# Attention rows and router logits of a token tile from one set of matmuls

**Profiler page.** The page is one execution under the profiler, slowest core; times in us unless marked ns, Lnnn a source line. Parts: engine busy times, 40 slices in busy tenths (PEclk is TensorE's granted clock), DMA queues, the critical chain, the costliest instruction groups (busy, mean ns, idle before and its releaser), DMA issues.

```text
span 367.0 us, 7006 instructions
## 1 busy us (share of the span) xinstructions
PE 354.4 (97%) x2672; PEld 321.1 (87%) x2672; DVE 230.5 (63%) x501; ACT 174.8 (48%) x297; POOL 69.2 (19%) x65
## 2 busy tenths in 40 slices
PE   8999999979999999999999999999999799999997
PEld 7877888868998989989899898998989698899986
DVE  6665888875573581835718457285460499998920
ACT  1232455422263563735728356174542399657422
POOL 4326679775000000000000000000002730000000
PEclk9998999978999999999999999999999899999999
DMA  7999997437309378394783846936101740101112
GB/s 222 420 415 405 400 396 274 150 105 254 125 4 349 125 271 283 114 324 139 255 311 114 293 164 222 335 129 229 59 19 57 202 129 0 59 29 59 58 40 103
DMA packets 30761, 70.11 MB, mean 191 GB/s; under 512 B 2320, under 2 KB 2832, under 8 KB 30224
## 3 DMA queue, kind: packets, MB, share of 16 engines
q1 hardware_dynamic: 26192, 59.25, 45.5%
q0 software_dynamic: 1920, 6.29, 5.2%
q10 hardware_dynamic: 2624, 4.22, 3.1%
HBM read 55.08 MB, written 14.68 MB: 190 GB/s over the span
## 4 chain that ended last, share of the span: by engine, by line
PE 80%; DMA 8%; DVE 6%; issue 2%; POOL 1%; ACT 1%; SPq 0%; DVEq 0%; POOLq 0%; ACTq 0%
PE bank L1117 76%; DMA qkv_sb<-qkv 6%; DVE w_raw L1061 2%; PE bank L1275 2%; PE bank L1175 2%; DMA x_all<-y_slots,gather_u 1%; DVE gate L1061 1%; POOL k_scaled L452 1%; PE bank L1192 1%; DVE h_sp L1082 1%; POOL x_all L513 1%; DMA y_slots<-y_out 0%; PE bank L1350 0%; DVE w_sp L1025 0%; DVE w_raw L1076 0%
## 5 line engine op out<-in xcount | busy, mean ns | idle before, releaser
L1117 PE MATMUL bank<-w_sp,h_sp 128*128 128x512 f32 (+1 forms) x480 | 106.8, 381 | 0.0
L1117 PEld LDWEIGHTS bank<-w_sp,h_sp 128*128 128x128 f32 x480 | 86.3, 188 | 16.5
L1117 PEld LDWEIGHTS bank<-x_sp,w_sp 128*128 128x128 f32 x768 | 93.2, 192 | 0.9 <-issue 0.3
L1117 PE MATMUL bank<-x_sp,w_sp 128*128 128x256 f32 x768 | 93.8, 283 | 0.1
L900 DVE TENSOR_TENSOR w_sp<-w_raw,w_sp 128x1024 fp32r<-128x1024 f32 x60 | 70.8, 1222 | 12.4 <-ACT w_sp L556 12.2
L556 ACT ACTIVATE w_sp<-w_raw 128x1024 fp32r<-128x1024 f32 x68 | 68.6, 1056 | 13.7 <-PE bank L1117 13.7
L977 DVE SCALAR_TENSOR_TENSOR h_sp<-bank,h_sp 128x512 fp32r<-128x512 f32 x32 | 22.1, 689 | 63.6 <-ACT h_sp L596 62.6
L513 POOL DMA_INDIRECT x_all<-y_slots,gather_u x12 | 12.4, 1031 | 193.6 <-DMA y_slots<-y_out 190.2
L596 ACT ACTIVATE h_sp<-bank 128x512 fp32r<-128x512 f32 x32 | 19.1, 597 | 48.1 <-PE bank L1117 48.1
L1117 PE MATMUL bank<-w_sp 128*128 128x384 f32 x192 | 36.8, 347 | 0.9 <-DVE prod L1076 0.5
L1117 PEld LDWEIGHTS bank<-w_sp 128*128 128x128 f32 x192 | 34.6, 195 | 2.7 <-DVE prod L1076 0.9
(11 more groups left out here) (128 smaller groups left out, 383.5 us busy)
## 6 DMA issues: line engine op xcount, KB each, us to landing
w_raw<-w SPq DMA_DIRECT2D x32, 1024.0 KB, 5.5
qkv_sb<-qkv SPq DMA_DIRECT2D x22, 512.0 KB, 11.8
x_slots<-zeros SPq DMA_DIRECT2D x4, 1024.0 KB, 15.3
x_in<-x_slots SPq DMA_DIRECT2D x7, 512.0 KB, 6.7
y_slots<-y_out ACTq DMA_DIRECT2D x7, 512.0 KB, 5.4
out<-x_in SPq DMA_DIRECT2D x11, 256.0 KB, 2.0
w_raw<-w_val SPq DMA_DIRECT2D x1, 1024.0 KB, 5.2
w_raw<-w_out SPq DMA_DIRECT2D x1, 1024.0 KB, 6.3
```

The lines of the kernel that those rows point to most:

```text
L1117: return nc.tensor.matmul(o, lhsT, rhs, start=start, stop=stop, skip_group_check=free)
```

**Starting point.**

- median of 3 runs: 366.82 us (365.78 to 368.38)
- the profiled execution's own time: 368.95 us
- its span, first to last instruction: 367.0 us
- PE busy: 354.4 us (97%)
- DVE busy: 230.5 us (63%)
- ACT busy: 174.8 us (48%)
- POOL busy: 69.2 us (19%)
- mean granted TensorE clock: 0.981 of full speed

**Task.**

```
x = attention(q, k, v, lam)                       # (2, 768, 512)
logits     = x @ w_gate                           # 8 per token
local_gate = sigmoid(x @ w_local)                 # 1 per token
e = argmax(logits) if s == 0 or local_gate < 0.5 else e of the token before
out[b, s] = softmax(logits)[e] * (relu(x[b, s] @ w1[e]) @ w2[e])
```

**Patch.** The router's columns and a copy of the 128 x 128 identity stand side by side in one SBUF tile, `w_x`, repeated for each of the four channel blocks. `rows_and_logits(t)` is the one PE call: for each block it multiplies `xT` as weights by 137 columns, of which 128 give the token rows and nine give that block's part of the logits. Nothing is accumulated over the blocks. The four results of 137 columns stand at a pitch of 256 in two neighbouring PSUM banks (2 and 3), which are one tensor now. DVE sums the four parts of each logit into SBUF (`sum_logits`), and signals `logit_ok`. ACT's `keep_x` waits for that signal, and copies four strips of 128. `choose` reads the logits from SBUF, and builds the second half of the picks from `fresh` and a constant of ones. Small constants and the counts of the tail move to other banks.

```
-        w_rt = sb("w_rt", [P, DT, E + 1])
+        w_x = sb("w_x", [P, DT, P + E + 1])
...
-        ps_x, ps_kv, ps_xT, ps_logit, ps_pick, ps_route = bank[2:8]
-
-        iota8_ps = ps_logit[:, 64:64 + E]
+        ps_x = two_banks[:, :].rearrange("p (d n) -> p d n", d=DT)
+        ps_kv, ps_xT, ps_pick, ps_route = bank[4:8]
+
+        iota8_ps = ps_kv[:, PAIRS * D:PAIRS * D + E]
+        ones8_ps = ps_kv[:, PAIRS * D + E:PAIRS * D + 2 * E]
...
+            act.wait_ge(ident_ok, 2)
+            nc.scalar.activation(w_x[:, :, 0:P], ident[:, :].unsqueeze(1).broadcast_to([P, DT, P]),
+                                 ACT.Copy).then_inc(w_x_ok, 1)
 
             def keep_x(t):
-                act.wait_ge(x_ok, t + 1)
-                nc.scalar.activation(x_all[:, t, :], ps_x[:, :], ACT.Copy).then_inc(x_kept, 1)
+                act.wait_ge(logit_ok, t + 1)
+                nc.scalar.activation(x_all[:, t, :].rearrange("p (d n) -> p d n", d=DT), ps_x[:, :, 0:P],
+                                     ACT.Copy).then_inc(x_kept, 1)
 
             def keep_xT(t):
                 act.wait_ge(xT_ok, t + 1)
                 if t >= 2:
-                    act.wait_ge(logit_ok, t - 1)
                     act.wait_ge(x_ok, t - 1)
...
+            def sum_logits(t):
+
+                dve.wait_ge(x_ok, t + 1)
+                nc.vector.tensor_reduce(logit[:, t, :], ps_x[:, :, P:P + E + 1].rearrange("p d e -> p e d"), AX_X,
+                                        ALU.add).then_inc(logit_ok, 1)
+
             def choose(t):
 
                 q = t % 2
                 dve.wait_ge(logit_ok, t + 1)
-                if t == B:
+                nc.vector.max(top_v[:, q, :], logit[:, t, 0:E])
+                link(nc.vector.tensor_scalar(fresh[:, q, :], logit[:, t, E:E + 1], fresh_below[:, 0:1], None, ALU.is_lt))
+                if t == B - 1:
                     nc.vector.memset(fresh_below[0:1, :], FRESH_BELOW)
-                nc.vector.max(top_v[:, q, :], ps_logit[:, 0:E])
-                link(nc.vector.tensor_copy(logit[:, t, :], ps_logit[:, 0:E + 1]))
-                nc.vector.tensor_scalar(fresh[:, q, :], ps_logit[:, E:E + 1], fresh_below[:, 0:1], None, ALU.is_lt)
                 link(nc.vector.max_index(top_i[:, q, :], top_v[:, q, :], logit[:, t, 0:E]))
...
-                nc.vector.tensor_scalar(pick[:, q, Q:Q + E], ps_logit[:, E:E + 1].broadcast_to([P, E]),
-                                        fresh_below[:, 0:1], None, ALU.is_ge).then_inc(pick_ok, 1)
+                nc.vector.tensor_scalar(pick[:, q, Q:Q + E], ones8_ps, fresh[:, q, :], None,
+                                        ALU.is_gt).then_inc(pick_ok, 1)
...
+                if t >= 1:
+                    sum_logits(t - 1)
                 if t < KEPT:
                     add_state(t)
...
             run_experts(TILES - 2)
+            sum_logits(TILES - 1)
             choose(TILES - 1)
...
                 if t:
                     pe.wait_ge(state_ok, t)
+                if t >= 2:
+                    pe.wait_ge(pick_ok, t - 1)
...
-            def transpose_x(t):
+            def rows_and_logits(t):
                 pe.wait_ge(xT_kept, t + 1)
+                if t == 0:
+                    pe.wait_ge(router_in, 16)
+                    pe.wait_ge(w_x_ok, 1)
                 if t:
                     pe.wait_ge(x_kept, t)
                 for d in range(DT):
-                    last = nc.tensor.transpose(ps_x[:, d * P:(d + 1) * P], xT[:, t % 2, d, :], ident[:, :])
+                    last = mm(ps_x[:, d, 0:P + E + 1], xT[:, t % 2, d, :], w_x[:, d, :], d % 2 == 0, d % 2 == 1, True)
                 last.then_inc(x_ok, 1)
-
-            def logits(t):
-                pe.wait_ge(xT_kept, t + 1)
-                if t == 0:
-                    pe.wait_ge(router_in, 16)
-                if t:
-                    pe.wait_ge(pick_ok, t)
-                for d in range(DT):
-                    last = mm(ps_logit[:, 0:E + 1], xT[:, t % 2, d, :], w_rt[:, d, :], d == 0, d == DT - 1)
-                last.then_inc(logit_ok, 1)
...
                 if t >= 1:
-                    logits(t - 1)
+                    rows_and_logits(t - 1)
                 if t >= B:
                     between(t)
                 if t < KEPT:
                     keys_values(t)
-                if t >= 1:
-                    transpose_x(t - 1)
...
-            logits(TILES - 1)
-            transpose_x(TILES - 1)
+            rows_and_logits(TILES - 1)
```

More of the change, by code:

```diff
@@ L150, in moe_kernel @@
         prod1 = sb("prod1", [P, DT, SEQ])
-        bank = [ctx.enter_context(nc.psum_tensor(f"bank{i}", [P, 512], F32)) for i in range(8)]
+        bank = [ctx.enter_context(nc.psum_tensor(f"bank{i}", [P, 512], F32)) for i in (0, 1)]
+        two_banks = ctx.enter_context(nc.psum_tensor("bank2_3", [P, 1024], F32))
+        bank += [two_banks[:, 0:512], two_banks[:, 512:1024]]
+        bank += [ctx.enter_context(nc.psum_tensor(f"bank{i}", [P, 512], F32)) for i in range(4, 8)]
         ps_scores = [bank[0], bank[1]]
-        ps_x, ps_kv, ps_xT, ps_logit, ps_pick, ps_route = bank[2:8]
-        iota8_ps = ps_logit[:, 64:64 + E]
+        ps_x = two_banks[:, :].rearrange("p (d n) -> p d n", d=DT)
+        ps_kv, ps_xT, ps_pick, ps_route = bank[4:8]
+        iota8_ps = ps_kv[:, PAIRS * D:PAIRS * D + E]
+        ones8_ps = ps_kv[:, PAIRS * D + E:PAIRS * D + 2 * E]
         ones_ps = ps_pick[0:E, P:2 * P]
@@ L193, in moe_kernel @@
         xT_kept = sem("xT_kept")
+        w_x_ok = sem("w_x_ok")
         logit_ok = sem("logit_ok")
@@ L528, in _ @@
         def _(act):
[L529 removed]
+            act.dma_start(w_x[:, :, P:P + E + 1], w_router).then_inc(router_in, 16)
             act.dma_start(conv_c[:, :, :], conv_t).then_inc(conv_in, 16)
+            act.wait_ge(ident_ok, 2)
+            nc.scalar.activation(w_x[:, :, 0:P], ident[:, :].unsqueeze(1).broadcast_to([P, DT, P]),
+                                 ACT.Copy).then_inc(w_x_ok, 1)
             def keep_x(t):
[L533 to L534 removed]
+                act.wait_ge(logit_ok, t + 1)
+                nc.scalar.activation(x_all[:, t, :].rearrange("p (d n) -> p d n", d=DT), ps_x[:, :, 0:P],
+                                     ACT.Copy).then_inc(x_kept, 1)
             def keep_xT(t):
@@ L806, in _ @@
             nc.vector.tensor_copy(iota8_ps, iota8[:, :])
+            nc.vector.memset(ones8_ps, 1.0)
             nc.vector.memset(ones_ps, 1.0)
@@ L937, in _ @@
             dve.wait_ge(counts_ok, 1)
-            link(nc.vector.tensor_copy(counts[:, :], ps_logit[:, 0:E]))
+            link(nc.vector.tensor_copy(counts[:, :], ps_xT[:, 0:E]))
             link(nc.vector.tensor_tensor(levels[:, :, :], counts[:, :].unsqueeze(1).broadcast_to([P, OVER, E]),
@@ L1261, in _ @@
             pe.wait_ge(diag_ok, 1)
-            mm(ps_logit[:, 0:E], ones[0:E, :], counts_d[:, :], True, True).then_inc(counts_ok, 1)
+            mm(ps_xT[:, 0:E], ones[0:E, :], counts_d[:, :], True, True).then_inc(counts_ok, 1)
             def transpose_in(sems, e, fresh_bank):
```

1 line of the change is left out of this document (removed).

**Outcome.** Faster: a run takes 0.97% less time than it did.

The changed kernel takes 364.52 us (median of 18 runs, 362.65 to 366.21) against 368.12 for the one before in 18 runs beside it (365.78 to 370.01). The ratio is 0.9903, with a 95% interval of 0.9882 to 0.9923: 3.6 us faster. The profiled execution took 365.82 us, 1.3 us above the median; its span is 363.6.

What follows compares the result with a forecast made beforehand. PE's fp32 line was taken as the bound, with tile 4's load before stage 4 and DVE close behind. Savings of 0.8 + 1.95 + 0.4 + 0.6, less 0.1, gave 3.65 us: 366.82 to 363.2 us, range 361.2 to 366.6.

Steps and rivals of the forecast that it cites:

- Stages 0 to 3 don't count: Early loop: tile 4's load binds until about 28.1 us, so savings there only lengthen PE's wait, to about 2.2 us.
- The start, at nothing: Before tile 4: no DMA added or moved, identity copy hidden under tile 0's wait, tile 4's load landing at 28.1 us.
- Stage 4, 0.8: Slow-clock stage: transposes of 1.05 us go, route and part of `within` fall into the slow stretch; 0.8 us saved.
- Stages 5 to 9, 1.95: Full loop stages: DVE binds at 5.47 us instead of 5.86, saving 5 x 0.39 = 1.95 us.
- Stages 10 and 11, 0.4: Last loop stages, without `add_state`: 5.05 us against 5.25, 0.20 less each, 0.4 us together.
- The tail, 0.6: After the loop: half-speed call of 2.0 us replaces logits and transposes of 2.59 us; 0.6 us saved.
- POOL lives on its lead: Stages 7 to 9: POOL's round stays about 5.86 us, its lead shrinks to 0.7 us, costing nothing; otherwise 1.2 us lost.
- Rival (A): PE's call: identity columns not hidden by weight loads, call 1.84 us against 1.58; 369.4 us, slower; chance 0.06.
- Rival (B): PE's longer wait and small gaps bring more 1.2 GHz stretches: one or two, 364.7 or 366.2 us, chance 0.14; more, 0.05.
- Rival (C): Tail: PE's wider call brings 2.4 GHz back before the last pick; 362.1 us; chance 0.10.
- Rival (D): Loop: POOL or DVE binds earlier than thought, 5 x 0.3 or 1.2 us lost; 364.4 to 364.9 us; chance 0.11.

Runs made afterwards that it cites:

- Experiment 7: Loads of tiles 2 and 3 moved ahead, three stores of zeros put behind tile 4's load: changed kernel 363.45 us, ratio 0.9868; kernel before 366.07 us, 0.9944.
- experiment 2: Changed kernel with the matmuls of the first two channel blocks issued twice in each call, 12 records instead of 8: 368.36 us, ratio 1.0011.
- experiment 3: Changed kernel with DVE's sum of the logit parts done twice, the second waiting for the first: 365.64 us in one run.
- Experiment 1: Kernel before with its transposes turned into ordinary fp32 matmuls with the identity, logits still apart: 372.27 us, ratio 1.0128.
- experiment 5: Changed kernel with 2 instead of 7 multiplications of zeros ahead of the last route in the tail: 366.1 us, ratio 0.9937.
- experiment 8: Changed kernel with 9 multiplications of zeros added ahead of the first route behind the loop: 365.43 us, ratio 0.9937.
- experiment 9: Changed kernel with the one call where the transposes stood, behind the keys and values: 366.18 us, ratio 0.9966.
- experiment 6: Loads of tiles 2 and 3 moved ahead, two stores of zeros behind tile 4's load, one behind tile 5's: changed kernel 368.19 us (0.9977), kernel before 369.19 us (1.0028).

**Why the prediction was right.**

I forecast 363.2 us from a median of 366.82, a gain of 3.65 us, and 3.6 was measured; the 364.52 stands on a median before of 368.12. What the change removes, what it adds and which stages count was right. That the sum comes so close is in part luck: several terms missed, and not all to one side. In the two profiles the way from tile 4's scores to the first expert gained 4.6 us where the sum had 3.65; 0.52 went ahead of it, and 0.67 in the last block, which is a draw. Up to the last `within` the two profiles differ by 3.12 us.

- **Stages 0 to 3 don't count:** right. The load of tile 4 bound again, and the wait grew to 2.26 us (forecast 2.2). Experiment 7 shows it from the other side.
- **The start, at nothing:** wrong by 0.52 us. I wrote that no DMA is added or moved and looked for the load of tile 4 at 28.1. No load moved, but the router's took another form, tile 0 starts half a microsecond later in every profile with the new call, and tile 4's load with it.
- **Stage 4, 0.8:** 0.63. `route` and `within` are at full speed in this profile, but the scores and the call ran in the slow stretch instead: 28.67 to 32.50, 3.83 us for 1.09 + 1.13.
- **Stages 5 to 9, 1.95:** 2.21, a full stage of 5.42 for 5.47. The number came out for a wrong reason. I let DVE bind at 5.47 with PE at 5.28. It is PE that binds (experiments 2 and 3): the call takes 1.13 us, not 1.0 (I had 1.18 as the upper end), which makes 5.86 - 1.58 + 1.13 = 5.41, and DVE's stage is its 0.18 us of wait shorter, 5.24. Two terms are mis-sized. I had the 128 added columns hidden whole behind what nine columns cost (I took it for the weight loads, which no run isolates); 0.14 us of them wasn't hidden. And DVE's 5.47 is 0.23 too much: 0.08, because I counted `add_state` to its end, though the next instruction starts 0.08 before it (55.95 to 56.29, of 0.42); and 0.15, because sum and `choose` cost no 0.08 but saved 0.07. The next instruction starts 0.10 us after the sum (66.43 to 66.53), the sum starts 0.09 before the mask's end, and from the largest-of-8 to the match it is 0.31 instead of 0.40 us.
- **Stages 10 and 11, 0.4:** 0.80. DVE's stage there is 4.82 us, not 5.05, high by the same 0.23; PE's own is 4.80, so the two are level. The line of before that I left out, of DVE in stage 11, gives 5.25 - 0.36 = 4.89 us of work, 0.50 less than in a full stage, where I took off 0.42:

```profile
74.49 0.17 DVE L870 COPY route_tok<-bank 128x10 f32<-128x10 f32 x1 [0.36 <-PE bank L1117]
```

- **The tail, 0.6:** 0.96 in this pair, but neither figure is shown. The other five profiles with the same tail have 17.07 to 18.94 us from the last `within` to the first expert, as against 17.33 to 18.14 in the three with the tail of before.
- **POOL lives on its lead:** right, and with more left than I said, 1.25 us at tile 9 where I had 0.7.
- **Rival (A), the page's rule:** the Trainium skill (TensorE: Matmul & The Clock Gate, Terms) has the transpose mode four times faster for fp32. Experiment 1 shows the direction, 1.09 against 0.59 us for a group, less than twice. It decides against turning transposes into matmuls, but not against joining them to matmuls whose weights are loaded anyway.
- **Rival (B):** half right. The longer wait did bring the clock down sooner, but one stretch took the place of one. The small gaps that I expected in every stage weren't there to be tested: PE is the bound and is busy 38.40 of 38.40 us from 33.0 to 71.4, at a clock of 1.00.
- **Rival (C):** not seen in this profile. The clock stayed at 0.50 in the tail from 76.5 to 83, wider work or not. Experiments 5 and 8 show that a stretch driven off there lands on the next work behind a wait. But over the executions on record the changed kernel did have the higher clock. The kept profiles at 0.99 or more that have the new call (experiments 2 and 9) lack the slow stretch in stage 4 and have the one in the tail. Which of the changed kernel's own stretches is missing in its faster executions stays open.
- **Rival (D):** not seen; experiment 3 puts DVE's slack in a full stage at about 0.2 us.

**What to carry to other kernels.**

Small matmuls that load the same weights should share the load: here 128 more columns on a matmul of nine cost 0.14 us where four transposes of their own cost 0.59, though the same columns as ordinary matmuls apart cost 1.09. Before moving a transfer, list who waits for its semaphore and what is queued behind that wait: moving the same stores gave ratios of 0.998, 0.987 and 0.983, where the changed kernel itself has 0.990, by what POOL had to do behind them (only 0.998 and 0.983 are clear of 0.990). When a tile gets a new layout, look at the load that fills it as well: here its packets rose with the pieces, and the kernel starts half a microsecond later. And don't take out filler work by its own price: in both profiles where PE's work around the last ranks was changed, a stretch at the lower clock fell on real work instead of zeros, and neither version was faster.

**What the runs showed of the hardware.**

A record of an fp32 matmul with 128 rows of weights took 0.111 us with 128 columns in a run of like ones, and records of nine and 137 columns averaged 0.115: up to there the columns matter little. In the loop, between groups of other shapes, a group of eight took 0.99 us with nine columns, 1.09 with 128 and 1.13 with 137, the last about 0.2 us more than eight times the 0.12 us that a further record cost.

The lower clock followed waits of PE of 1.07 and 2.42 us before, of 2.26 and 2.33 us after, of 1.81 and 1.49 in experiment 5, of 3.13 in experiment 6, and of 1.04 and 1.16 in experiment 8. Not every wait of that length brought it: in experiment 9 PE waited 1.34 and 1.23 us in stage 4 and stayed at full clock.

DVE's subtraction of 128 x 512 took 0.68 us with POOL idle. It took 1.28 us in the changed kernel, where POOL still split weights for its first 0.73 us, and 1.76 us in experiment 2, where POOL did so for 1.21 us; so the time added is eight to nine tenths of the overlap. In the tail it stands on the way to the first expert.
